# Attention, a token mixer and a gated layer on one core: output weights split earlier, value blocks halved on GpSimd, angle weights loaded last

## The chip, the cores and the metric

The kernel runs on one core of a Trainium2 chip. The core's engines work side by side and meet only at semaphores: TensorE (PE) multiplies matrices, VectorE (DVE), ScalarE (ACT) and GpSimd (POOL) do elementwise work, and SyncE (SP) issues the transfers between the memory (HBM) and the on-chip memory (SBUF). Matrix products are summed in PSUM. The metric is the device time of one execution in microseconds (us); less is better.

## The reference

Three layers follow each other, all in fp32, with B = 2, H = 8, S = 768, D = 64:

```
k_sum = k in blocks of 32, max;   v_sum = v in blocks of 32, mean
scores = [q k^T / 8 inside |i-j| < 16,  q k_sum^T / 8 + log 32];   x = softmax(scores) @ [v, v_sum]
theta = x @ w_theta;   y = w_tok_r @ (x cos theta) + w_tok_i @ (x sin theta);   u = x + y
x = u + relu(u @ w_ch)
h = gelu(x @ w_in);   u, v = halves of h;   v_n = layernorm(v) * g_ln
out = x + (u * (w_sg @ v_n + b_sg)) @ w_out
```

w_theta is the angle weight, w_sg the gate weight and w_out the output weight.

## The kernel before

Outside attention every fp32 product is made of three TensorE products of rounded operands: each operand is split in a high part (rounded to fp32r) and a low part, the remainder (raw minus high), and high x high, high x low and low x high are summed. Names end in `h` and `l`: `woh` and `wol` are the parts of the output weights, whose raw form is `wow`. The high part is made by ScalarE with a copy, the low part by GpSimd or VectorE with a subtraction. Who makes which part, and in what order, is written out by hand for each engine; an engine works its list in order and waits in it.

*Attention* goes over eight pairs of heads. The queries `qs`, keys `kt` and transposed values `vt` of a pair have two buffers, the windowed values `vs` four. `pair_step(pair, more, more2)` stands in each engine's list once per pair i and already works for pairs i+1 and i+2. In step i:

- VectorE finds the maximum of each key block of pair i+2 (`key_max`, L971), scales the value means of pair i+1 (`mean`), scores and masks pair i+1 in two halves (`masked`, L1002, twelve tiles with their maxima `negmax`), divides pair i-1 (`divide`, `normalise`), and sums the value blocks of pair i+2 (`sum_values`, L993: 768 columns to 24).
- GpSimd lays out the key windows (`windows`, L576), spreads the key maxima (`spread_key_max`, L586) and the value means (`spread_vmean`, L595), and makes an eighth of the low angle weights (`lo("att", ...)`, L566).
- ScalarE takes the exponentials (L741), copies the turned probabilities out of PSUM (L750) and makes an eighth of the high angle weights (`hi("att", ...)`, L763).
- TensorE multiplies queries and keys (L1348), turns the probabilities (L1366) and weighs the values (L1385).
- SP loads what pairs i+2 and i+3 need when a buffer is free, and an eighth of `w_att` (131 KB) into one of two buffers `raw`.

Next comes the *angle stage*: `angle(t)` for twelve tiles of 128 tokens. The first one waits until all low angle weights are there (`w_lo`, `JOBS_ATT`). On ScalarE two tile copies, a table load and `w0h`, the high part of the first token weights, stand ahead of the first angle tile.

The token products and the wide products with w_ch and w_in follow. Then come the *seven gate products* (`gate_product`, 0 to 6, 36 matmuls each, L1538 to L1540). They combine halves of the tokens so that seven half-size products do the work of eight; `g_t1` to `g_t4` and `w22` are the combined weights, `g_s1` to `g_s4` and `z22` the combined values, each with its high and low part. VectorE adds each finished product into `acc` (L1229). When a part of `acc` is complete (`PARTS`, five parts: 0, 1, 4 of 1536 columns, 2 of 512 and 3 of 1024), VectorE multiplies it by `gate` (L1235), ScalarE rounds it to `gh` (L906) and GpSimd subtracts to `gl` (L721). The *output product* starts when parts 0, 1 and 2 of `gl` and all of `wol` are there (L1329).

## Time and profile before

| | |
|---|---|
| median of 3 runs | 371.6 us (370.37 to 372.12) |
| the profiled execution | 370.88 us, span 368.9 us |
| TensorE busy | 349.1 us, 95% of the span |
| TensorE weight loads | 307.5 us, 83% |
| VectorE busy | 256.2 us, 69% |
| ScalarE busy | 176.4 us, 48% |
| GpSimd busy | 175.9 us, 48% |
| read from and written to HBM | 28.92 MB and 3.15 MB |

The span runs from the first to the last instruction of one profiled execution, and the shares are of it. They are averages over stages: attention fills the first 59 us, the angle stage goes to about 104, the gate products run from 286 to 333, and the output product ends the kernel. In a row of a timeline the first number is the start in us from the beginning of the span, the second how long the row lasted; `x3` says that three instructions are merged, and the bracket at the end how long the engine had been idle before and what ended that. `L1229` is line 1229 of the kernel before.

### The profile page before, as it was taken

How to read it: one execution, taken by the hardware profiler on the slowest of the kernel's cores; microseconds unless marked ns; L12 is line 12 of the kernel's file. 1: busy time of each engine (PE TensorE's matmuls, PEld its weight loads, DVE VectorE, ACT ScalarE, POOL GpSimd, SP SyncE). 2: the span in 40 equal slices, each digit the busy share in tenths (PEclk: the TensorE clock that was granted, in tenths of full speed). 3: DMA queues.
4: the chain of work that ended last, by engine and by line, in shares of the span. 5: the costliest groups of instructions: out<-in, count | busy, mean ns of one | idle time of the engine just before them, and what ended most of it. 6: DMA issues, size and time to landing. Idle time of an engine off the chain costs nothing.

```text
span 368.9 us, 6229 instructions
## 1 busy us (share of the span) xinstructions
PE 349.1 (95%) x2496; PEld 307.5 (83%) x2496; DVE 256.2 (69%) x477; ACT 176.4 (48%) x279; POOL 175.9 (48%) x101
## 2 busy tenths in 40 slices
PE   7779879999999999999999999999999999979996
PEld 3667667877799999999988888888888999977885
DVE  3889986899779999998523223325993859996222
ACT  1779998799964335460442325136443523322000
POOL 2475733898869000424529984019200045996000
PEclk9989999999999999999999999999999999999999
DMA  7999959000000000300302226000000300001222
GB/s 254 413 404 407 384 184 356 0 1 2 1 2 0 2 0 0 115 0 2 100 0 59 57 57 258 0 0 2 0 0 2 114 0 2 1 0 59 85 108 93
DMA packets 10685, 32.48 MB, mean 88 GB/s; under 512 B 1312, under 2 KB 2592, under 8 KB 9888
## 3 DMA queue, kind: packets, MB, share of 16 engines
q1 hardware_dynamic: 10656, 32.07, 23.6%
q8 instruction: 20, 0.33, 0.4%
q14 instruction: 9, 0.07, 0.1%
HBM read 28.92 MB, written 3.15 MB: 87 GB/s over the span
## 4 chain that ended last, share of the span: by engine, by line
PE 58%; DVE 18%; ACT 10%; POOL 5%; issue 5%; DMA 1%; SPq 0%; DVEq 0%; ACTq 0%
PE ps L1329 38%; PE ps L1470 4%; PE ps L1471 3%; PE ps L1472 3%; POOL gl L721 3%; ACT probs L741 2%; DVE resid L1129 2%; DVE probs L1002 2%; DVE y L1118 2%; PE ps L1540 2%; PE ps L1539 2%; PE ps L1538 2%; POOL wol L727 2%; PE ps L1348 2%; DMA vt<-v_t 1%
## 5 line engine op out<-in xcount | busy, mean ns | idle before, releaser
L741 ACT ACTIVATE probs<-probs,negmax 128x120 f32<-128x120 f32 x96 | 30.3, 385 | 10.0 <-DVE negmax L1002 10.0
L1129 DVE TENSOR_TENSOR resid<-resid,ps 128x384 f32<-128x384 f32 (+3 forms) x28 | 25.2, 945 | 6.7 <-PE ps L1472 6.7
L1192 DVE SCALAR_TENSOR_TENSOR resid<-ps,resid 128x512 f32<-128x512 f32 x12 | 8.3, 692 | 24.1 <-PE ps L1329 24.1
L1470 PE MATMUL ps<-w1h,x 128*128 128x384 f32 x72 | 24.1, 335 | 0.6 <-issue 0.6
L1470 PE MATMUL ps<-w0h,zh 128*128 128x384 f32 x72 | 24.2, 337 | 0.4 <-DVE t1l L1135 0.4
L1201 DVE BATCH_NORM_STATS2 stats<-vraw 128x6 f32<-128x512 f32 x12 | 8.3, 694 | 22.6 <-ACT vraw L912 22.6
L1319 DVE TENSOR_TENSOR resid<-resid,ps 128x512 f32<-128x512 f32 x12 | 8.2, 687 | 21.6 <-PE ps L1329 21.6
L677 POOL TENSOR_TENSOR ul<-resid,uh 128x2048 fp32r<-128x2048 f32 x3 | 14.1, 4704 | 16.6 <-ACT uh L883 16.6
L1229 DVE SCALAR_TENSOR_TENSOR acc<-ps,gln,acc 128x384 f32<-128x384 f32 (+1 forms) x28 | 18.6, 721 | 4.5 <-PE ps L1540 4.5
L692 POOL TENSOR_TENSOR g_t3l<-g_t,g_wh 128x1152 fp32r<-128x1152 f32 x1 | 2.7, 2692 | 39.2 <-ACT g_wh L896 39.2
L1329 PE MATMUL ps<-gh,woh 128*128 128x512 f32 x48 | 18.8, 391 | 2.8 <-POOL gl L721 2.8
L1002 DVE CUSTOM_DVE_ANT_0 probs<-ps,mask 128x120 f32<-128x120 f32 x96 | 20.5, 271 | 1.2 <-PE ps L1348 1.2
L623 POOL TENSOR_TENSOR wi1l<-wi,w1h 128x1152 fp32r<-128x1152 f32 x2 | 5.3, 2688 | 32.3 <-DVE t1l L1135 32.3
L1329 PE MATMUL ps<-wth,xth 128*128 128x512 f32 x48 | 19.8, 413 | 0.9 <-DVE ang L1103 0.6
L1385 PE MATMUL ps<-vs,pt 120*64 120x65 f32 x384 | 15.7, 234 | 4.1 <-DVE x_nat L1024 3.5
L1329 PE MATMUL ps<-wth,xtl 128*128 128x512 f32 x48 | 18.9, 393 | 0.0
L1329 PE MATMUL ps<-wtl,xth 128*128 128x512 f32 x48 | 18.7, 390 | 0.0
L1329 PE MATMUL ps<-uh,wcl 128*128 128x512 f32 x48 | 18.7, 389 | 0.0
L1329 PE MATMUL ps<-ul,wch 128*128 128x512 f32 x48 | 18.7, 389 | 0.0
L1329 PE MATMUL ps<-gl,woh 128*128 128x512 f32 x48 | 18.7, 389 | 0.0
L721 POOL TENSOR_TENSOR gl<-acc,gh 128x1536 fp32r<-128x1536 f32 (+2 forms) x5 | 15.6, 3128 | 6.5 <-ACT gh L906 6.4
L1329 PE MATMUL ps<-uh,wch 128*128 128x512 f32 x48 | 18.7, 389 | 0.0
(212 smaller groups left out, 1174.6 us busy)
## 6 DMA issues: line engine op xcount, KB each, us to landing
vs<-v_win SPq DMA_DIRECT2D x8, 780.0 KB, 8.5
kt<-k_t SPq DMA_DIRECT2D x8, 400.0 KB, 7.0
qs<-q_t SPq DMA_DIRECT2D x8, 384.0 KB, 5.7
vt<-v_t SPq DMA_DIRECT2D x8, 384.0 KB, 6.7
out<-resid SPq DMA_DIRECT2D x12, 256.0 KB, 2.0
t<-w_tokr SPq DMA_DIRECT2D x2, 1152.0 KB, 8.2
raw_in<-w_in SPq DMA_DIRECT2D x8, 256.0 KB, 2.7
g_t<-w_sg SPq DMA_DIRECT2D x3, 576.0 KB, 7.1
```

The lines of the kernel that those rows point to most:

```text
L677: pool.tensor_tensor(wide_chunk(ul, c), wide_chunk(resid, c), wide_chunk(uh, c).bitcast(F32), ALU.subtract).then_inc(ul_done, 1)
L721: pool.tensor_tensor(gate_part(gl, n), summed(n), gate_part(gh, n).bitcast(F32), ALU.subtract).then_inc(gl_done, 1)
L741: last = act.activation(p, p, ACT.Exp, bias=negmax[s][:, j:j + 1], scale=-1.0)
L1002: last = dve.tensor_tensor_reduce(out=probs[s][:, j * COLS:(j + 1) * COLS], in0=scores(h, g)[:, w * COLS:(w + 1) * COLS], in1=mask[:, kind ...
L1129: dve.tensor_tensor(into, into, ps[:, TOK_BANKS[q][n], 0:CH].unsqueeze(1).broadcast_to([P, len(range(first, end, step)), CH]), ALU.add).th ...
L1192: dve.scalar_tensor_tensor(out=wide_tile(resid, k, c), in0=bank_b(k)[:, 0:WIDE], scalar=0.0, in1=wide_tile(resid, k, c), op0=ALU.max, op1= ...
L1229: return dve.scalar_tensor_tensor(out=out, in0=ps[:, SG_BANKS[p][n], 0:CH].unsqueeze(1).broadcast_to([P, count, CH]), scalar=gln[:, n:n + ...
L1329: last = pe.matmul(dst, a, b, start=n == 0, stop=n == len(every) - 1)
L1385: last = pe.matmul(pv(h)[QT * c:QT * c + QT, t, r, :], pt[h][0:COLS, ds(half_of(r, w // GROUP) // QT * GROUP * P + w * QT, QT)], vs[i % V_ ...
L1470: pe.matmul(dst, zh_q[:, z], wh_q[:, w], start=j == 0, stop=False)
L1471: pe.matmul(dst, zh_q[:, z], wl_q[:, w], start=False, stop=False)
L1472: last = pe.matmul(dst, zl_q[:, z], wh_q[:, w], start=False, stop=j == TPB - 1)
```

## The change

Three things are moved, and the semaphore counts are fitted to that.

*Value blocks.* For pairs 2 to 7 GpSimd adds the two halves of each value block (`halve_values`, 384 columns out), right behind the windows of the same pair, and VectorE sums blocks of 16 instead of 32. The load of the next `vt` waits for the halving, not for the sum.

*Angle weights.* `w_att` is loaded by one transfer of 1 MB behind the last pair's values into `wtw`, which lies where `w0h` comes later. GpSimd makes the high parts (`angle_w`, a cast) and the low parts, four of 512 columns each, in its steps 6 and 7. ScalarE no longer has a part in it, but waits for all four low parts before it writes `w0h`.

*Output weights.* ScalarE rounds `woh` during the first gate product and VectorE makes `wol` behind the first sums; before, ScalarE did it behind product 3 and GpSimd behind `z22l`. `g_t2h` gets another place in SBUF, which is free only after product 0. GpSimd takes over `w22l` from VectorE and makes `g_t4l` after `g_s4l` instead of before.

On GpSimd at the end of attention (steps 5 to 7) stood, with `ks` the key windows, `vs` the spread value means and `wtl` the low angle weights:

```order
L576 COPY ks_95<-kt_118 128x12x96 [waits scores_done,k_in1]
L586 COPY ks_95<-kmax_116 128x12x24 [waits scores_done,kmax_found]
L595 COPY vs_98<-vmean_104 24x1560 [waits v_in2,vmean_done]
L566 TENSOR_TENSOR wtl<-raw_71,wth 128x256 [waits angle_w_hi]
L595 COPY vs_99<-vmean_105 24x1560 [waits v_in3,vmean_done]
L566 TENSOR_TENSOR wtl<-raw_70,wth 128x256 [waits angle_w_hi]
L566 TENSOR_TENSOR wtl<-raw_71,wth 128x256 [waits angle_w_hi]
L623 TENSOR_TENSOR w0l<-t_84,w0h 128x1152 [waits tok_w_hi] x2
```

and now stands:

```order
L581 COPY ks_95<-kt_121 128x12x96 [waits scores_done,k_in1]
L616 TENSOR_TENSOR vhalf_118<-vt_101 128x384 [waits vsum_made,vt_in1]
L591 COPY ks_95<-kmax_116 128x12x24 [waits scores_done,kmax_found]
L600 COPY vs_98<-vmean_104 24x1560 [waits v_in2,vmean_done]
L600 COPY vs_99<-vmean_105 24x1560 [waits v_in3,vmean_done]
L607 CAST wth<-wtw 128x512 [waits w_att_in]
L571 TENSOR_TENSOR wtl<-wtw,wth 128x512 [waits angle_w_hi]
```

The halving stands between the two copies into `ks`. The small remainders are gone from the steps, and behind the last value-mean copy the last two rows stand four times in all, ahead of `w0l`.

On SP the transfers there were these (`t`: token weights, `wi`: the others of them):

```order
L464 DMA vs_98<-v_win 128x1560 [waits pv_done]
L464 DMA qs_93<-q_t 128x768 [waits scores_done]
L460 DMA raw_71<-w_att 128x256 [waits w_lo]
L464 DMA vs_99<-v_win 128x1560 [waits pv_done]
L460 DMA raw_70<-w_att 128x256 [waits w_lo]
L460 DMA raw_71<-w_att 128x256 [waits w_lo]
L464 DMA t_84<-w_tokr 128x2304
L464 DMA t_85<-w_tokr 128x2304
L464 DMA wi_86<-w_toki 128x2304 [waits windows_done]
L464 DMA t_87<-w_toki 128x2304 [waits w_lo]
```

and are these:

```order
L467 DMA vs_98<-v_win 128x1560 [waits pv_done]
L467 DMA qs_93<-q_t 128x768 [waits scores_done]
L467 DMA vs_99<-v_win 128x1560 [waits pv_done]
L467 DMA wtw<-w_att 128x2048
L467 DMA t_84<-w_tokr 128x2304
L467 DMA t_85<-w_tokr 128x2304
L467 DMA wi_86<-w_toki 128x2304 [waits kmax_done,windows_done]
L467 DMA t_87<-w_toki 128x2304 [waits w_lo]
```

The one load of all angle weights stands behind the last `vs` and ahead of the token weights.

On GpSimd in the gate products, from the first remainder of product 3's weights to part 1 of `gl`:

```order
L692 TENSOR_TENSOR g_t3l<-g_t_150,g_wh_146 128x1152 [waits g_w_hi,g_t_made]
L692 TENSOR_TENSOR g_t4l<-g_t_151,g_wl_148 128x1152 [waits g_w_hi]
L714 TENSOR_TENSOR g_s4l<-vraw_133,x2h 128x1536 [waits g_z_hi]
L721 TENSOR_TENSOR gl<-acc,gh 128x4x384 [waits gh_done]
L714 TENSOR_TENSOR z22l<-vraw_134,x2h 128x1536 [waits g_z_hi]
L727 TENSOR_TENSOR wol<-wow,woh 128x2048 [waits out_hi]
L721 TENSOR_TENSOR gl<-acc,gh 128x4x384 [waits gh_done]
```

and now:

```order
L716 TENSOR_TENSOR g_t3l<-g_t_153,g_wh_149 128x1152 [waits g_w_hi,g_t_made]
L716 TENSOR_TENSOR w22l<-w_155,g_wl_150 128x1152 [waits g_w_hi,g_t1_made]
L739 TENSOR_TENSOR g_s4l<-vraw_136,x2h 128x1536 [waits g_z_hi]
L716 TENSOR_TENSOR g_t4l<-g_t_154,g_wl_151 128x1152 [waits g_w_hi]
L747 TENSOR_TENSOR gl<-acc,gh 128x4x384 [waits gh_done]
L739 TENSOR_TENSOR z22l<-vraw_137,x2h 128x1536 [waits g_z_hi]
L747 TENSOR_TENSOR gl<-acc,gh 128x4x384 [waits gh_done]
```

`wol` has gone, `w22l` has come, and `g_t4l` stands between `g_s4l` and the first `gl`.

On VectorE at the first gate products, from the combined weight `g_t1` (shown as g_t_157 and g_t_160) to the sum of product 2:

```order
L1272 TENSOR_TENSOR g_t_157<-w_152,g_t_149 128x1152 [waits g_t_made,gate_done,w22_in,late_in]
L1262 TENSOR_TENSOR g_t2l<-g_t_149,g_t2h 128x1152 [waits g_w_hi,g_t1_made]
L1229 SCALAR_TENSOR_TENSOR acc<-ps,gln,bsg 128x2x384 [waits sg_done] x4
L1256 TENSOR_TENSOR g_s1l<-vraw_133,x2h 128x1536 [waits g_z_hi]
L1262 TENSOR_TENSOR g_t1l<-g_t_157,g_wh_145 128x1152 [waits g_w_hi]
L1262 TENSOR_TENSOR w22l<-w_152,g_wl_147 128x1152 [waits g_w_hi]
L1229 SCALAR_TENSOR_TENSOR acc<-ps,gln,acc 128x2x384 [waits sg_used,sg_done] x4
```

and now:

```order
L1293 TENSOR_TENSOR g_t_160<-w_155,g_t_152 128x1152 [waits g_t_made,gate_done,w22_in,late_in]
L1277 TENSOR_TENSOR g_s1l<-vraw_136,x2h 128x1536 [waits g_z_hi]
L1250 SCALAR_TENSOR_TENSOR acc<-ps,gln,bsg 128x2x384 [waits sg_done] x4
L1283 TENSOR_TENSOR g_t2l<-g_t_152,g_t2h 128x1152 [waits g_w_hi,g_t1_made]
L1283 TENSOR_TENSOR g_t1l<-g_t_160,g_wh_148 128x1152 [waits g_w_hi]
L1301 TENSOR_TENSOR wol<-wow,woh 128x2048 [waits out_hi]
L1250 SCALAR_TENSOR_TENSOR acc<-ps,gln,acc 128x2x384 [waits sg_used,sg_done] x4
```

`g_s1l` is now ahead of the first sums and `g_t2l` behind them, and `wol` has taken the place of `w22l`.

The diff, without its context and the new semaphores:

```diff
--- before.py
+++ after.py
@@ -81,2 +81 @@
-W_ATT = KD * DM // 8
-JOBS_ATT, JOBS_IN = 8, 8
+JOBS_ATT, JOBS_IN = 4, 8
@@ -170,0 +170,2 @@
+        vhalf = [at(f"vhalf{s}", 174272 + 1536 * s, S // 2) for s in range(2)]
+        wtw = at("wtw", 69632, KD * DM)
@@ -213 +214 @@
-        g_t2h = at("g_t2h", 4096, SG_W, F32R)
+        g_t2h = at("g_t2h", 20480, SG_W, F32R)
@@ -382 +385 @@
-                return [(wth, wtl, n * W_ATT, W_ATT, 0)]
+                return [(wth, wtl, n * DM, DM, n * DM)]
@@ -390 +393 @@
-            return raw_in[s] if stage in ("in_u", "in_v") else raw[s]
+            return wtw if stage == "att" else raw_in[s] if stage in ("in_u", "in_v") else raw[s]
@@ -499 +501,0 @@
-            load_w(w_att, 0, 0, 0, W_ATT)
@@ -508 +510,4 @@
-                    sp.wait_ge(vsum_made, i + 2)
+                    if i < 1:
+                        sp.wait_ge(vsum_made, i + 2)
+                    else:
+                        sp.wait_ge(vhalf_made, i)
@@ -517,2 +521,0 @@
-                if more:
-                    load_w(w_att, i + 1, i + 1, 1 - s, W_ATT)
@@ -520,0 +524 @@
+            load(wtw[:, :], w_att, 0, w_att_in)
@@ -525,0 +530 @@
+            sp.wait_ge(kmax_done, PAIRS)
@@ -598,0 +604,15 @@
+            def angle_w(n):
+                pool.wait_ge(w_att_in, 16)
+                pool.tensor_copy(rows(wth, n, DM), rows(wtw, n, DM)).then_inc(angle_w_hi, 1)
+            def halve_values(pair):
+                i, s, m = pair
+                pool.wait_ge(vt_in[s], m * 16 + 16)
+                if i >= 4:
+                    pool.wait_ge(vsum_made, i - 1)
+                v = vt[s][:, :].rearrange("p (n two w) -> p n two w", two=2, w=BLOCK // 2)
+                pool.tensor_tensor(vhalf[s][:, :].rearrange("p (n w) -> p n w", w=BLOCK // 2),
+                                   v[:, :, 0, :], v[:, :, 1, :], ALU.add).then_inc(vhalf_made, 1)
@@ -612,0 +633 @@
+                    halve_values((i + 2, s, m + 1))
@@ -616 +637,4 @@
-                lo("att", i, i, s)
+                if i >= PAIRS - 2:
+                    for n in range(2 * (i - PAIRS + 2), 2 * (i - PAIRS + 2) + 2):
+                        angle_w(n)
+                        lo("att", n, n, s)
@@ -710 +734,2 @@
-            gate_w_lo(g_t4l, g_t4, g_wl[1], 7)
+            pool.wait_ge(g_t1_made, 1)
+            gate_w_lo(w22l, w22, g_wl[0], 5)
@@ -717,0 +743 @@
+            gate_w_lo(g_t4l, g_t4, g_wl[1], 7)
@@ -726,2 +751,0 @@
-            pool.wait_ge(out_hi, 1)
-            pool.tensor_tensor(wol[:, :], wow[:, :], woh[:, :].bitcast(F32), ALU.subtract).then_inc(out_lo, 1)
@@ -759,7 +782,0 @@
-            def hi(stage, n, job, s, m):
-                act.wait_ge(w_loaded[s], m * 16 + 16)
-                for high, _, first, cols, at_raw in pieces(stage, n):
-                    last = act.activation(high[:, ds(first, cols)], raw[s][:, at_raw:at_raw + cols], ACT.Copy)
-                last.then_inc(angle_w_hi, 1)
@@ -783 +799,0 @@
-                hi("att", i, i, pair[1], pair[2])
@@ -811,0 +828 @@
+                    act.wait_ge(w_lo, JOBS_ATT)
@@ -877 +894 @@
-                act.wait_ge(w_loaded[n % 2], (J_IN + n) // 2 * 16 + 16)
+                act.wait_ge(w_loaded[n % 2], n // 2 * 16 + 16)
@@ -941,2 +957,0 @@
-            act.wait_ge(g_t_made, 2)
-            gate_w(g_t2h, g_t2)
@@ -943,0 +959,2 @@
+            act.wait_ge(out_in, 16)
+            act.activation(woh[:, :], wow[:, :], ACT.Copy).then_inc(out_hi, 1)
@@ -944,0 +962,2 @@
+            act.wait_ge(g_t_made, 2)
+            gate_w(g_t2h, g_t2)
@@ -955,2 +973,0 @@
-            act.wait_ge(out_in, 16)
-            act.activation(woh[:, :], wow[:, :], ACT.Copy).then_inc(out_hi, 1)
@@ -990,2 +1007,5 @@
-                dve.wait_ge(vt_in[s], m * 16 + 16)
-                if i >= 2:
+                if i < 2:
+                    dve.wait_ge(vt_in[s], m * 16 + 16)
+                    parts, width = vt[s], BLOCK
+                else:
+                    dve.wait_ge(vhalf_made, i - 1)
@@ -993 +1013,2 @@
-                dve.tensor_reduce(vsum[s][:, :], vt[s][:, :].rearrange("p (n w) -> p n w", w=BLOCK),
+                    parts, width = vhalf[s], BLOCK // 2
+                dve.tensor_reduce(vsum[s][:, :], parts[:, :].rearrange("p (n w) -> p n w", w=width),
@@ -1273,2 +1294 @@
-            dve.wait_ge(g_t1_made, 1)
-            gate_w_lo(g_t2l, g_t2, g_t2h, 3)
+            strip_lo(g_s1l, g_s1, 2, 5)
@@ -1277 +1297,2 @@
-            strip_lo(g_s1l, g_s1, 2, 5)
+            dve.wait_ge(g_t1_made, 1)
+            gate_w_lo(g_t2l, g_t2, g_t2h, 3)
@@ -1279 +1300,2 @@
-            gate_w_lo(w22l, w22, g_wl[0], 5)
+            dve.wait_ge(out_hi, 1)
+            dve.tensor_tensor(wol[:, :], wow[:, :], woh[:, :].bitcast(F32), ALU.subtract).then_inc(out_lo, 1)
@@ -1561 +1583 @@
-            pe.wait_ge(g_w_dve, 3)
+            pe.wait_ge(g_w_lo, 4)
@@ -1564 +1586 @@
-            pe.wait_ge(g_w_lo, 4)
+            pe.wait_ge(g_w_lo, 5)
@@ -1620 +1642 @@
-        "w_att": weight_pieces(moe_w_theta, KD, JOBS_ATT),
+        "w_att": weight_pieces(moe_w_theta, KD, 1),
```

## Rows read from the trace of the kernel before

**Rows 1.** Busy time by stretch: us, then each engine, clock, DMA share, GB/s.
```profile
37.58:43.31 5.73, 4.81 (x125) 3.94 (x121) 5.66 (x32) 5.35 (x17) 3.61 (x5) 1.00 1.04 404
43.31:49.05 5.74, 4.67 (x125) 3.80 (x121) 5.67 (x33) 5.36 (x17) 3.62 (x5) 1.00 0.48 183
...
286.11:332.81 46.70, 43.95 (x254) 43.66 (x252) 41.05 (x40) 16.84 (x14) 28.18 (x9) 1.00 0.07 23
```

**Rows 2.** Timeline of VectorE, attention: start, us, operation, idle before.
```profile
20.16 0.95 DVE L971 TENSOR_REDUCE kmax<-kt 128x24 f32<-128x768 f32 x1 [1.62 <-DMA kt<-k_t]
...
40.77 0.94 DVE L993 TENSOR_REDUCE vsum<-vt 128x24 f32<-128x768 f32 x1
41.63 0.27 DVE L1002 CUSTOM_DVE_ANT_0 probs<-ps,mask 128x120 f32<-128x120 f32 x1
```

**Rows 3.** Timeline of TensorE, end of attention.
```profile
59.41 0.50 PE L1329 MATMUL ps<-wth,xth 128*128 128x512 f32 x1 [0.20 <-POOL wtl L566]
```

**Rows 4.** Timeline of GpSimd, end of attention.
```profile
49.38 1.47 POOL L595 COPY vs<-vmean 24x1560 f32<-24x1560 f32 x1
...
58.62 0.74 POOL L566 TENSOR_TENSOR wtl<-raw,wth 128x256 fp32r<-128x256 f32 x1 [3.88 <-ACT wth L763]
```

**Rows 5.** Timeline of TensorE, start of the output product.
```profile
332.81 0.47 PE L1329 MATMUL ps<-gh,woh 128*128 128x512 f32 x1 [2.75 <-POOL gl L721]
```

**Rows 6.** Timeline of VectorE, gate products.
```profile
300.39 1.02 DVE L1229 SCALAR_TENSOR_TENSOR acc<-ps,gln,acc 128x768 f32<-128x768 f32 x1 [2.60 <-PE ps L1540]
...
308.35 3.47 DVE L1235 TENSOR_TENSOR acc<-acc,gate 128x1536 f32<-128x1536 f32 x1
...
319.77 2.28 DVE L1235 TENSOR_TENSOR acc<-acc,gate 128x1536 f32<-128x1536 f32 x1
321.97 1.66 DVE L1229 SCALAR_TENSOR_TENSOR acc<-ps,gln,acc 128x384 f32<-128x384 f32 x3
...
324.50 7.02 DVE L1235 TENSOR_TENSOR acc<-acc,gate 128x512 f32<-128x512 f32 x2
```

**Rows 7.** Groups of VectorE by shape: busy us, mean ns of one.
```profile
L993 DVE TENSOR_REDUCE vsum<-vt 128x24 f32<-128x768 f32 x8 | 7.5, 942 | 2.9 <-DMA vt<-v_t 2.9
...
L1129 DVE TENSOR_TENSOR resid<-resid,ps 128x384 f32<-128x384 f32 x12 | 6.0, 545 | 1.0 <-PE ps L1472 1.0
...
L1185 DVE TENSOR_TENSOR wcl<-wcw,wch 128x2048 fp32r<-128x2048 f32 x1 | 2.3, 2293 | 1.4 <-ACT wch L874 1.4
```

**Rows 8.** Timeline of GpSimd, gate products.
```profile
306.70 3.51 POOL L714 TENSOR_TENSOR g_s4l<-vraw,x2h 128x1536 fp32r<-128x1536 f32 x1 [1.25 <-ACT x2h L902]
...
320.40 6.14 POOL L727 TENSOR_TENSOR wol<-wow,woh 128x2048 fp32r<-128x2048 f32 x1
326.50 8.59 POOL L721 TENSOR_TENSOR gl<-acc,gh 128x1536 fp32r<-128x1536 f32 x3
```

**Rows 9.** Groups of GpSimd by shape.
```profile
L634 POOL TENSOR_TENSOR zi<-zi,x_nat 128x512 f32<-128x512 f32 x12 | 15.6, 1301 | 2.7 <-ACT zi L798 2.6
...
L576 POOL COPY ks<-kt 128x1152 f32<-128x1152 f32 x8 | 9.2, 1144 | 6.5 <-DMA kt<-k_t 6.5
```

**Rows 10.** Timeline of ScalarE, attention and start of the angle stage.
```profile
42.38 0.41 ACT L763 ACTIVATE wth<-raw 128x256 fp32r<-128x256 f32 x1
42.96 0.97 ACT L741 ACTIVATE probs<-probs,negmax 128x120 f32<-128x120 f32 x3 [0.18 <-DVE negmax L1002]
...
59.88 1.28 ACT L828 ACT_TABLE_LOAD   x1
```

**Rows 11.** DMA issues: KB each, median us to landing.
```profile
wow<-w_out SPq DMA_DIRECT2D x1, 1024.0 KB, 4.9
```

**Rows 12.** Timeline of ScalarE, gate products.
```profile
313.26 1.90 ACT L956 ACTIVATE woh<-wow 128x2048 fp32r<-128x2048 f32 x1
```

**Rows 13.** Busy time by stretch, where the granted clock falls.
```profile
21.00:23.60 2.60, 0.57 (x14) 0.47 (x14) 2.53 (x18) 2.05 (x8) 2.06 (x4) 1.00 1.06 402
23.60:28.30 4.70, 4.70 (x89) 3.91 (x90) 4.64 (x28) 3.94 (x11) 3.24 (x4) 0.64 1.02 397
```

More of the change, by code:

```diff
@@ L239, in build @@
         windows_done = sem("windows_done")
+        vhalf_made = sem("vhalf_made")
         vsum_made = sem("vsum_made")
+        w_att_in = sem("w_att_in")
         vmean_done = sem("vmean_done")
@@ L940, in _ @@
             act.wait_ge(gate_done, NWIDE * KD)
+            gate_strip(2, g_s1)
+            act.wait_ge(out_in, 16)
+            act.activation(woh[:, :], wow[:, :], ACT.Copy).then_inc(out_hi, 1)
+            act.wait_ge(sg_done, KD)
             act.wait_ge(g_t_made, 2)
             gate_w(g_t2h, g_t2)
-            gate_strip(2, g_s1)
-            act.wait_ge(sg_done, KD)
             act.wait_ge(g_t1_made, 1)
@@ L1272, in _ @@
             dve.tensor_tensor(g_t1[:, :], w22[:, :], g_t2[:, :], ALU.subtract).then_inc(g_t1_made, 1)
+            strip_lo(g_s1l, g_s1, 2, 5)
+            for n in range(KD):
+                first_sums(n)
             dve.wait_ge(g_t1_made, 1)
             gate_w_lo(g_t2l, g_t2, g_t2h, 3)
-            for n in range(KD):
-                first_sums(n)
-            strip_lo(g_s1l, g_s1, 2, 5)
             gate_w_lo(g_t1l, g_t1, g_wh[0], 4)
-            gate_w_lo(w22l, w22, g_wl[0], 5)
+            dve.wait_ge(out_hi, 1)
+            dve.tensor_tensor(wol[:, :], wow[:, :], woh[:, :].bitcast(F32), ALU.subtract).then_inc(out_lo, 1)
             for n in range(KD):
```

## The prediction

> **What bounds the kernel now.** I read the busy time by stage first. In one pair of attention, 37.58 to 43.31 us, VectorE is busy 5.66 of 5.73 us, ScalarE 5.35, TensorE 4.81, GpSimd 3.61 [rows 1]: attention is bound by VectorE. From 286.11 to 332.81 us, the seven gate products, TensorE is busy 43.95 of 46.70 us [rows 1], so at most 2.75 us can be won there. The stages between are untouched and I take them as one block that shifts with its start.
>
> Then VectorE's timeline. The sum of the value blocks (vsum) starts at 40.77, the next score group at 41.63 [rows 2]: 0.86 us per pair, with VectorE back to back around it. Five of the six sums that change lie in this run, steps 1 to 5, from 20.16 us. The other one (pair 2) lies before VectorE's wait of 1.62 us for the keys of pair 3 [rows 2] and is worth nothing.
>
> At the end of attention TensorE starts the first angle product at 59.41 after waiting 0.20 us for GpSimd's last weight remainder [rows 3, 4]: its own work was done at 59.21. Two things have to be early for the angle stage: TensorE and GpSimd.
>
> Last the tail of the gate products. TensorE waits 2.75 us, to 332.81, for gl, the remainder of the gated values [rows 5]. On VectorE the multiplications by gate take 3.47 and 2.28 us for 1536 columns and together 7.02 us for 512 + 1024 columns [rows 6], although a subtraction over 2048 columns takes 2.29 us alone [rows 7]. The slow ones all overlap GpSimd: the one at 308.35 lasts until 311.82, which is 1.6 us after g_s4l ends at 306.70 + 3.51 = 310.21; the one at 319.77 ends 1.6 us after z22l makes way for wol at 320.40; and wol, which should take some 4.7 us at g_s4l's rate, takes 6.14, the 1.6 us of that multiplication more [rows 6, 8]. So two-input operations on the two engines take turns, whole instructions at a time, and each time GpSimd ended with its next instruction ready (320.4, 326.5) the waiting VectorE went first. Those with one input in PSUM don't wait: the sum at 300.39 takes its usual 1.02 us beside GpSimd's g_t3l [rows 6].
>
> **The change, part by part.**
>
> *Halved value blocks.* The reduction goes from 768 to 384 input columns. No row shows a 384-column one. Lower bound of the saving: nothing, if the cost were per output (24 as before). Upper: half of 942 ns. The nearest rows are operations with 384 columns at 545 ns [rows 7] against 942: 0.40 us less. I take 0.40, five times: 2.0 us. GpSimd pays: one two-input addition over 384 columns. That takes 1301 ns for 512 columns [rows 9], so about 1.0 us; per pair it then does 3.61 - 0.74 (the weight remainder, [rows 4]) + 1.0 = 3.9 us in a new period of 5.33. It runs ahead: its window copy needs only keys and old scores, and it no longer waits for ScalarE's rounding, so the halving of pair i+2 ends some 2 us before VectorE asks. Behind it on GpSimd the key-maximum copy is queued, and the query-key product and SP's next key load wait for that. In step 0, the only place where it may come late, the halving of pair 2 pushes that copy back by about 1 us, and VectorE's 1.62 us wait for the next keys [rows 2] covers it. Uncovered, it would cost 1 us once.
>
> Can the others follow 5.33 us? ScalarE was busy 5.35 [rows 1] and waited for VectorE's maxima, 0.18 us after the rounding of wth alone [rows 10]; it loses that rounding, 0.41 us [rows 10], and so keeps 5.33 - 4.94, about 0.4 us a pair. TensorE stays at 4.8. Each pair loads 128 partitions of 1560 + 800 + 768 + 768 fp32, 1.99 MB, which at the 404 GB/s of the row is 4.9 us. The DMA engines were already full (share 1.04) and are 0.48 full in the next step [rows 1], so they finish at about 46 us; the 131 KB pieces of w_att no longer stand in between. One of them (131 KB / 404 GB/s) stood ahead of the keys waited for at 20.16: 0.3 us more. Attention gains 2.3 us on VectorE.
>
> *Angle weights last, on GpSimd.* SP issues the 1 MB load right behind the last v_win load. All pair data are through 2.0 to 2.3 us earlier than 46, that is at about 44; 1.05 MB more take 2.6, and with some 1 to 2 us of latency the weights land at about 48. GpSimd's last value-mean copy moves from 49.38 [rows 4] to 47.1 and ends at 48.5. Then four casts of 512 columns and four subtractions at 1.27 (1.30 [rows 9] less overlap). The cast has no row. From below: the one-input copy, 1144 ns for 1152 columns [rows 9], by columns 0.51. From above: the two-input price, 1.30. I take 0.6, the copy's rate with a start cost, since GpSimd writes fp32r in its subtractions at the same rate as fp32. 4 x 1.93 = 7.7: ready at 56.2. TensorE is ready at 59.21 - 2.3 = 56.9. So GpSimd is hidden with 0.7 us to spare, and the angle stage starts 59.41 - 56.95 = 2.45 us earlier; ScalarE's new wait before w0h comes after a table load that ends at 61.16 [rows 10] - 2.4, later than 56.2: nothing.
>
> The Trainium skill (GPSIMD Engine Reference, section 3.1) gives 769 ns for 512 elements in a tight GpSimd loop. By that page's figure the last remainder would be ready at 56.7, still ahead of TensorE, and the sum would stand.
>
> *Output weights split early.* The load is issued when the gate's wide product ends, 286.3, and takes 4.9 us to land [rows 11]: 291.2. ScalarE rounds woh in 1.90 us [rows 12] to 293.1, then g_t2h in 1.2 to 294.3, VectorE makes g_t2l in 1.4 to 295.7 and g_t1l to 297.0 (its 2.29 for 2048 columns [rows 7] scaled). The seven products take 43.95 / 7 = 6.28 us each, so product 2 starts at 298.7: hidden by 3 us. wol costs VectorE 2.29, from 297.0 to 299.3, before its sum at 300.39, which followed 2.60 us of idling [rows 6]. GpSimd starts no work before 300: no turn-taking. So the move costs nothing and takes 6.14 us off GpSimd. But g_t4l moves behind g_s4l. Followed with turns, a 1536-column operation at 3.5 us on GpSimd and 1.65 on VectorE: g_s4l ends 310.2; multiplication 0 to 311.85 as before; g_t4l (2.65) to 314.5; gl 0 to 318.0; z22l to 321.5, before product 6 needs it at 323.8; multiplication 1 waits for it and ends 323.15 (was 322.05); the four sums of product 5 end 325.35; gl 1 has started at 324.7, after ScalarE's rounding of 1.5 us, and ends 328.2; multiplications 2 and 3 to 328.8 and 329.9; gl 2 waits for the latter and ends 331.1. TensorE starts at 331.2 instead of 332.81: 1.6 us. What is late next is still gl; product 6 ends at 330.06.
>
> Sum: 2.4 + 1.6 = 4.0. The profiled execution took 370.88 (span 368.9), so 366.9. The three runs have their median at 371.6, 0.7 above it; put against that it is 367.6. I take the middle, 367.2.
>
> **Rivals.** *The cast at the two-input price.* 4 x (1.27 + 1.27) = 10.2 from 48.5 is 58.7; the angle stage gains 0.7, together 2.3: 368.9 on the same footing. (370.88 - 2.3, plus the 0.35 by which I stand above the profiled execution). For: GpSimd's operations that write fp32r are all at 2.5 ns a column. Against: those have two inputs, and its copies with one input are more than twice as fast per column [rows 9].
>
> *GpSimd wins the turn at 310.2.* g_t4l goes first, multiplication 0 ends 314.5 instead of 311.85, the sums of products 3 and 4 come 2.65 later and product 5, which needs the banks of product 4 at 286.11 + 5 x 6.28 = 317.5, stalls about 2.5; the whole gate gain is gone: 2.5 in all, 368.7. Against: both turns seen in the rows went to VectorE. The Trainium skill (SBUF — State Buffer, "Who interferes with whom") says that the one that issues first gets the shared ports for its whole instruction; by that rule VectorE, waiting since 308.4, goes first, as the two turns show.
>
> *Attention doesn't follow VectorE.* ScalarE's, TensorE's or the DMA's chain sets in at 5.5 to 5.6: half of the 2.0 is lost, 368.2.
>
> *Slower than before.* The one mechanism: the cast to fp32r on GpSimd is no copy but a slow conversion. All of w_lo stands behind it, and TensorE, w0h and the load of t4 behind that. TensorE starts at 48.5 + 4 (c + 1.27); the gain of 1.6 at the gate is spent at 61.0, that is c above 1.85 us, 3.6 ns a column. At c = 3 it would be 65.6, a loss of 6.2 less the 1.6: 370.88 + 0.35 + 4.6 = 375.8. GpSimd's two-input subtraction takes 2.5 ns a column [rows 9], and it writes fp32r at that rate.
>
> *Low clock.* After TensorE had worked 0.57 of 2.60 us (21.00 to 23.60), its granted clock was 0.64 for the next 4.7 us, between the full 2.4 GHz and 1.2 GHz [rows 13]. What it cost is inside the steps counted here. The spell can go or fall elsewhere: 0.3 us either way, in the range.
>
> **How the numbers follow.** Forecast 0.60; cast at the two-input price 0.12; turn lost 0.10; attention not following 0.12; slow conversion 0.06. The forecast's own range is 366.2 to 368.2 (0.40 per sum uncertain by 0.1, turns by 0.3, reference by 0.35). To hold 8 in 10 it takes in the three middle cases: 366.0 to 369.3. A measurement of this kernel can tell about 0.5%, 1.9 us: below 369.7 is faster. Faster 0.87, within 0.08, slower 0.05.
>
> **What would show it.** Vsum near 0.54 us and a VectorE period near 5.33; GpSimd's casts near 0.6 us and the first angle product near 56.9 with no wait for wtl (a wait there is the second rival or the slow one); wol on VectorE between 296 and 300; multiplication 0 ending near 309.4 on the new clock with g_t4l behind it; TensorE's wait before the output product near 1.2 us. I am wrong if the period stays above 5.5, if TensorE waits for GpSimd at the angle product, or if product 5 stalls.

## The result, and the profile after

The changed kernel took 366.72 us in the median of four executions (366.04 to 369.16) beside 371.86 for the kernel before; the ratio is 0.9876, with a 95% interval of 0.984 to 0.9911. It was run twice more for the experiments: 367.34 and 367.70 in the median of six, ratios 0.9906 (0.9879 to 0.9933) and 0.9888 (0.9863 to 0.9913). All 16 executions together have their median at 367.4, 4.2 us below the 371.6 of before.

The profiled execution took 366.04 us (span 364.2), against 370.88 (368.9) before. Two pairs of attention and the seven gate products, busy time by stretch, columns as in [rows 1]:

```profile
25.20:30.60 5.40, 4.84 (x128) 4.00 (x129) 5.33 (x33) 5.31 (x16) 4.53 (x6) 1.00 1.03 411
36.00:41.30 5.30, 4.67 (x127) 3.85 (x125) 5.23 (x32) 5.04 (x15) 4.41 (x5) 1.00 1.03 394
283.31:328.20 44.89, 43.95 (x253) 43.65 (x252) 40.39 (x40) 16.83 (x14) 25.09 (x9) 1.00 0.07 24
```

VectorE's timeline, sums and key maxima of two steps, which answers to [rows 2]:

```profile
19.78 0.95 DVE L988 TENSOR_REDUCE kmax<-kt 128x24 f32<-128x768 f32 x1 [2.72 <-DMA kt<-k_t]
22.98 0.54 DVE L1014 TENSOR_REDUCE vsum<-vhalf 128x24 f32<-128x384 f32 x1
25.12 0.94 DVE L988 TENSOR_REDUCE kmax<-kt 128x24 f32<-128x768 f32 x1
28.32 0.54 DVE L1014 TENSOR_REDUCE vsum<-vhalf 128x24 f32<-128x384 f32 x1
```

The sum is 0.54 us, the maxima are 5.34 us apart, and VectorE is still busy throughout. The DMA share of 1.03 in both stretches says that the transfers fill their engines there, which is what the experiments below come back to. The end of attention, GpSimd's timeline and then TensorE's (answers to [rows 3, 4]):

```profile
46.84 1.48 POOL L600 COPY vs<-vmean 24x1560 f32<-24x1560 f32 x1 [2.86 <-DVE vmean L999]
48.28 0.60 POOL L607 CAST wth<-wtw 128x512 fp32r<-128x512 f32 x1
...
54.71 1.28 POOL L571 TENSOR_TENSOR wtl<-wtw,wth 128x512 fp32r<-128x512 f32 x1
```

```profile
54.77 1.89 PE L1407 MATMUL ps<-vs,pt 120*64 120x65 f32 x48
56.59 0.50 PE L1351 MATMUL ps<-wth,xth 128*128 128x512 f32 x1
```

The last remainder is there at 55.99, and the first angle product starts at 56.59 with no wait: 2.82 us earlier than before. Everything up to the gate products is shifted by that. In the gate tail, VectorE's, GpSimd's and TensorE's timelines ([rows 5, 6, 8]):

```profile
294.05 2.29 DVE L1301 TENSOR_TENSOR wol<-wow,woh 128x2048 fp32r<-128x2048 f32 x1
305.56 3.48 DVE L1256 TENSOR_TENSOR acc<-acc,gate 128x1536 f32<-128x1536 f32 x1
```

```profile
303.91 3.51 POOL L739 TENSOR_TENSOR g_s4l<-vraw,x2h 128x1536 fp32r<-128x1536 f32 x1 [1.24 <-ACT x2h L919]
307.38 4.20 POOL L716 TENSOR_TENSOR g_t4l<-g_t,g_wl 128x1152 fp32r<-128x1152 f32 x1
321.73 3.51 POOL L747 TENSOR_TENSOR gl<-acc,gh 128x1536 fp32r<-128x1536 f32 x1 [3.22 <-ACT gh L923]
326.53 3.95 POOL L747 TENSOR_TENSOR gl<-acc,gh 128x512 fp32r<-128x512 f32 x2 [1.29 <-ACT gh L923]
```

```profile
328.20 0.47 PE L1351 MATMUL ps<-gh,woh 128*128 128x512 f32 x1 [0.94 <-POOL gl L747]
```

VectorE went first at the turn behind `g_s4l` (303.91 + 3.51 = 307.42): its multiplication, which had begun at 305.56, ends 1.6 us after that, and `g_t4l` on GpSimd takes 4.20 us instead of the 2.68 that it took before the change. The wait ahead of the output product is 0.94 us instead of 2.75: 1.8 more, 4.6 in all at this point.

### The profile page after: what moved, and what is told of

Same layout as the page of the kernel before. It is cut to its first block, busy times and chain, and to the rows that moved or that the text cites. A ratio compares the mean times of both kernels' runs of the same rounds, so it can differ in the third digit from the quotient of the medians.

```text
span 364.2 us, 6226 instructions
## 1 busy us (share of the span) xinstructions
PE 347.4 (95%) x2496; PEld 306.1 (84%) x2496; DVE 253.2 (70%) x477; ACT 173.7 (48%) x271; POOL 180.5 (50%) x107
## 4 chain that ended last, share of the span: by engine, by line
PE 59%; DVE 21%; ACT 7%; issue 6%; DMA 4%; POOL 2%; SPq 1%; DVEq 0%; ACTq 0%; POOLq 0%
PE ps L1351 38%; DMA vs<-v_win 4%; PE ps L1492 4%; PE ps L1493 3%; PE ps L1494 3%; DVE acc L1256 3%; DVE acc L1250 3%; DVE resid L1150 2%; DVE y L1139 2%; PE ps L1562 2%; PE ps L1560 2%; PE ps L1561 2%; PE ps L1407 2%; DVE zr L1134 1%; PE ps L1370 1%
## 5 line engine op out<-in xcount | busy, mean ns | idle before, releaser
L1351 PE MATMUL ps<-gh,wol 128*128 128x512 f32 x48 | 18.7, 389 | 0.0
L1351 PE MATMUL ps<-wvh,x2h 128*128 128x512 f32 x48 | 18.7, 389 | 0.0
```

Of the source, the lines that this page charges most:

```text
L1351: last = pe.matmul(dst, a, b, start=n == 0, stop=n == len(every) - 1)
```

## The experiments

For each profiled execution two numbers are used: when the first angle product starts (what attention gave), and how long it is from there to the output product (what the gate part gave; the stages between are the same).

| kernel | first angle product | from there to the output product | median, ratio to before (95%) |
|---|---|---|---|
| before | 59.41 | 273.40 | |
| changed | 56.59 | 271.61 | 366.72, 0.9876 |
| e1, gate part alone | 59.41 | 271.64 | 368.76, 0.9931 (0.9911 to 0.995) |
| e2, attention part alone | 59.45 | 273.39 | 370.35, 0.996 (0.9933 to 0.9987) |
| e3, halving alone | 61.96 | 273.31 | 371.21, 0.9989 (0.9965 to 1.0012) |
| e4, late angle weights alone | 59.24 | 273.41 | 370.82, 0.9984 (0.996 to 1.0008) |
| e5, changed again | 59.25 | 271.64 | 367.34, 0.9906 |
| e6, second part of gl on VectorE | 59.46 | 270.44 | 367.79, 0.9897 (0.986 to 0.9934) |
| e7, g_t4l ahead of g_s4l | 60.63 | 272.14 | 368.70, 0.9925 (0.9892 to 0.9958) |
| e8, casts twice | 61.60 | 271.62 | 369.06, 0.9941 (0.9912 to 0.9971) |
| e9, less v_win | 56.09 | 271.64 | 366.06, 0.9842 (0.9812 to 0.9872) |
| e10, held weight load | 56.73 | 271.62 | 366.36, 0.9851 (0.9818 to 0.9885) |
| e11, e6 and e10 together | 58.36 | 270.53 | 367.14, 0.9874 (0.985 to 0.9898) |
| e12, changed, third time | 58.16 | 271.62 | 367.70, 0.9888 |

The second number is the same within 0.1 us for kernels with the same gate part. The first is not: the changed kernel alone has 56.59, 59.25 and 58.16.

**The two parts, each alone.** e1 is the kernel before with these lines moved (GpSimd, ScalarE, VectorE) and `g_s1l`, `g_t2l` and `g_t2h` as in the changed kernel, e2 the changed kernel with all of them moved back:

```
-gate_w_lo(g_t4l, ...); late_z_lo(g_s4l, ...)            -wol = wow - woh, behind z22l
+gate_w_lo(w22l, ...); late_z_lo(g_s4l, ...); gate_w_lo(g_t4l, ...)
-woh = wow, behind gated_hi(0)        +woh = wow, behind gate_strip(2, g_s1)
-gate_w_lo(w22l, ...)                 +wol = wow - woh, behind gate_w_lo(g_t1l, ...)
```

> The kernel before with the gate part of the change alone: output weights split early, w22l on GpSimd, g_t4l behind g_s4l; attention and angle weights as before. Theory (the two parts are independent and add): the angle stage starts at 59.4 as before, TensorE's wait for gl ahead of the output product falls from 2.75 to about 0.9 us as in the changed kernel, the time falls by 1.6 to 1.9 us. Rival (the tail's gain depends on what attention left, or is given back at the end by the output product): less than 0.8 us.

> The changed kernel with the gate part undone: halved value blocks and late angle weights rounded by GpSimd stay. Theory (parts add): first angle product near 56.6 as in the changed kernel, a wait of about 2.75 us ahead of the output product as before, 2.8 us less than the kernel before. Rival (the stages between soak up part of an earlier start): the output product starts less than 2 us earlier.

TensorE in the gate part alone:

```profile
331.05 0.47 PE L1350 MATMUL ps<-gh,woh 128*128 128x512 f32 x1 [0.94 <-POOL gl L742]
```

The output product starts 1.76 us earlier than before, as the theory had it, and the rival (less than 0.8 us) falls. The medians say 2.9 (1.9 to 3.3), more than the profile shows. Attention alone was missed: its time falls by 1.3 us only (0.5 to 2.5), and in its profile the first angle product is not early at all, though VectorE's last sum is at 44.27 as in the changed kernel (44.32). What lies between is on TensorE:

```profile
38.91 0.43 PE L1369 MATMUL ps<-ks,qs 64*64 64x120 f32 x5 [1.39 <-issue]
50.16 0.51 PE L1387 MATMUL ps<-ident,probs 64*120 64x64 f32 x11 [1.09 <-issue]
```

"issue" means that TensorE waited for nothing that the profile names; such a wait is called a stand here. The granted clock was 0.50 from 52 to 58 us, soon behind the second one, and 1.00 behind the first.

**The two edits of attention.** e3 adds the first pair of lines to the kernel before (the next `vt` load then waits for the halving, as in the change), e4 the second:

```
+vhalf = vt[first half of block] + vt[second half]      (GpSimd)
+vsum = sum(vhalf), 384 columns                         (VectorE, pairs 2 to 7)

-load_w(w_att, i + 1, ...), one per pair; wth by ScalarE
+load(wtw, w_att) behind all pairs; wth by GpSimd in its last two steps
```

> The kernel before with the halving alone: w_att still comes in eight pieces and ScalarE rounds them, one per pair. Theory: vsum 0.54 us; the first weight piece stands ahead of the keys again, so VectorE's wait near 20 us is 0.3 to 0.4 us later than in the changed kernel. ScalarE keeps its rounding of 0.41 us; it was busy 5.35 us per pair before, so the period is 5.35 to 5.45 and not clearly above: first angle product at 57.1 to 57.8, 1.6 to 2.3 us less than the kernel before. Rival (ScalarE or the DMA becomes the bound, so that the late angle weights are what makes the halving pay): period 5.55 or more, gain under 1.2 us.

> The kernel before with the late angle weights alone: one transfer behind the pairs, rounded on GpSimd; the value sums stay over 768 columns on VectorE. Theory: the period stays 5.73 us (VectorE bounds it, ScalarE's relief is worth nothing); keys of pair 3 come 0.3 to 0.4 us earlier and the wait of 0.2 us for the last remainder goes; with GpSimd's last value-mean copy near 49.0 its last remainder is ready near 58.1, TensorE at 58.6 to 58.9: gain 0.5 to 0.8 us. Rival (ScalarE held VectorE back through the maxima, and its relief is a part of the gain): period 5.6 or less, gain 1.2 us or more.

With the halving alone VectorE's period was 5.33 to 5.34 for three pairs, so ScalarE can carry its rounding and the rival falls. VectorE's wait for the keys near 20 us ended at 19.39, earlier than in the changed kernel (19.78) and not later, as the theory had it. Then the keys came 0.43 us late once (`[0.43 <-DMA kt<-k_t]` at 35.90), and TensorE stood:

```profile
42.52 0.84 PE L1375 MATMUL ps<-ks,qs 64*64 64x120 f32 x22
46.07 0.56 PE L1375 MATMUL ps<-ks,qs 64*64 64x120 f32 x2 [2.71 <-issue]
```

TensorE, VectorE and the clock in that stretch and behind it:

```profile
44.00:46.00 2.00, 0.00 (x0) 0.00 (x0) 0.98 (x2) 0.59 (x3) 1.76 (x2) 0.99 0.68 259
46.00:52.00 6.00, 5.93 (x85) 4.74 (x86) 3.06 (x25) 3.29 (x9) 1.67 (x2) 0.50 0.21 53
336.00:340.00 4.00, 4.00 (x12) 3.12 (x11) 3.18 (x3) 0.81 (x1) 1.54 (x1) 0.57 0.01 4
```

First nothing runs on TensorE, then it is busy at half clock and VectorE waits for it. This execution, 374.89 us, is the slowest of the twelve of e3, so it lost more than a usual one. The median is no different from before: neither theory had that. The late angle weights alone keep the period of 5.73, so the rival falls, and do not stand; they gain 0.17 us at the first angle product instead of the 0.5 to 0.8 expected, the wtl wait that is gone. The keys were not earlier (20.27).

The last row is another thing: behind the wait of 2.75 us ahead of the output product the clock was 0.57 for 4 us, and from there to the end took 37.7 us (373.0 less 335.27) instead of 36.1 (368.9 less 332.81). One of the four profiles with a wait of 2.75 us shows this, that slowest one, and none of the ten with a wait under 1 us. It is hardly what e1 gained beyond 1.8 us: over all executions of that series the mean granted clock was 0.9898 before and 0.9905 in e1, and among the 35 of before a hundredth of clock went with 1.2 us, which makes about 0.1 us. What gave the rest stays open.

**The changed kernel again, and what TensorE stands for.**

> The changed kernel again, unchanged, for its spread beside the two parts measured alone (gate part alone 368.76 us, attention part alone 370.35, before 371.63; all medians). Theory (the parts add, 2.9 + 1.3 = 4.2 us): median 367.4, and the spread of the attention part alone, 367.7 to 372.0, shows again in the changed kernel, because a spell of low TensorE clock costs more where TensorE has less slack beside VectorE. Rival (four runs of the changed kernel so far have given its true median): 366.7 and a spread of under 3 us.

The median, 367.34, is the theory's; the spread, 2.9 us, is not the 4.3 us of attention alone. And it is not a low clock that comes first in the profile, as the theory's reason had it, but a stand:

```profile
42.03 0.84 PE L1370 MATMUL ps<-ks,qs 64*64 64x120 f32 x22
44.96 0.52 PE L1370 MATMUL ps<-ks,qs 64*64 64x120 f32 x2 [2.09 <-issue]
```

It is the place of e3, after 22 of the same 24 matmuls. Counted from the start of the trace, every stand of over 1 us comes behind 1217, 1473 or 1729 matmuls and weight loads, in all kernels: these places are 256 instructions apart, as if TensorE's list came in blocks. The DMA view has two queues of kind "instruction"; one moves 16 KB at a time, seven or eight times in attention. In e5, from 42.50 to 42.75 us (packets, MB, share of the 16 DMA engines):

```profile
q1 hardware_dynamic: 21, 0.10, 100.8%
q8 instruction: 1, 0.02, 26.9%
```

Read in steps of 0.25 us, its fourth and fifth transfer came here:

| kernel | 4th | 5th | TensorE stood | until |
|---|---|---|---|---|
| before | 36.5 | 41.75 | no | |
| gate part alone | 36.25 | 42.0 | no | |
| late angle weights alone | 37.0 | 42.0 | no | |
| changed | 35.0 | 39.75 | no | |
| changed, e5 | 35.25 | 42.5 | 2.09 | 44.96 |
| changed, e12 | 36.25 | 40.25 | 1.81 | 38.88 |
| attention part alone | 36.25 | 40.25 | 1.39 | 38.91 |
| halving alone | 35.5 | 43.25 | 2.71 | 46.07 |
| gl on VectorE, e6 | 35.25 | 42.5 | 2.36 | 45.19 |
| g_t4l early, e7 | 35.0 | 42.5 | 2.00 | 45.12 |
| casts twice, e8 | 37.5 | 44.0 | 1.45 | 46.65 |
| less v_win, e9 | 33.0 | 37.5 | no | |
| held load, e10 | 35.0 | 40.5 | no | |
| both, e11 | 36.5 | 40.5 | 1.54 | 39.13 |

(Waits on "issue" below 0.5 us are left out.) Each stand ends 2.5 to 2.8 us after one of these transfers (44.96 less 42.5; 38.88 less 36.25), also the two of 1.1 us that end near 50 and 53 us (in e2 and e8, transfers at 47.5 and 50.5). That makes a condition. In the kernel before the place after 22 matmuls is reached at about 45.1 (this product starts at 44.39), and 41.75 + 2.6 is 44.4: in time by 0.7. With the halved sums TensorE is there at 42.5 to 43.5 where nothing has held it up by more than 0.5 us or so; a transfer at 39.75 is in time, one at 42.5 costs 2 us, and in e5 the low clock behind it another one (its last sum is 0.37 us earlier than that of the first profile, its first angle product 2.66 later). Of the eight profiles with halved sums and neither smaller nor held loads seven had a stand, of the three with whole sums none.

The Trainium skill (Runtime: NRT & Kernel Launch, "Instruction fetch mechanics") says that an engine gets its instructions in blocks of 16 KiB over a DMA queue of its own, and calls the cost of a block mostly hidden. The size agrees with the transfers here; hidden they were not in seven of these eight profiles, in which the data filled the DMA engines: 1.1 to 2.7 us a time.

**Does the data hold the transfer up?** Either the loads are made smaller, or those behind the last pair's are held back (the angle weights, `t2` and `t3`: 3.4 MB, not 2.2 as the expectation has it):

```
 load_v(i), i >= 5:   columns 0 to 389 of 1560
```

> The changed kernel with the window loads of v (v_win) of the last three pairs cut to a quarter of their columns, 195 KB instead of 780 KB each; the last three pairs then compute with stale values, so the output is not the reference's. In the profiled executions of all kernels with halved value blocks but one, TensorE stood 1.4 to 2.7 us in one place, the query-key product near 43 to 45 us, for nothing that the profile names, until 2.3 to 2.7 us after a 16 KB instruction transfer that came at 42.5 to 44.0; in the first profile of the changed kernel that transfer came at 39.75 and TensorE did not stand. Theory (the instruction transfer is queued behind the data, which fills the DMA engines, and TensorE, now 2.2 us ahead of the kernel before, reaches the end of its instructions first): with 0.6 MB less per pair the transfer comes at 40.5 or earlier, the stand goes, first angle product 56.4 to 57.0, median 365 to 366.3 and a spread under 2 us. Rival (the transfer is asked for too late whatever the DMA engines carry): the stand of about 2 us near 43 us and the start near 59.3 stay, median 367.3.

```
 over_pairs(sp, step)
+sp.wait_ge(kmax_found, PAIRS)
 load(wtw[:, :], w_att, 0, w_att_in)
```

> The changed kernel with one wait added on SyncE: the 1 MB load of the angle weights, and the loads of t2 and t3 behind it, wait for the last pair's key maximum (about 41.7 us) instead of being issued at 39 to 40 us. Nothing is queued behind the wait but loads that are needed later. Theory (it is these 2.2 MB in the queues that hold up the instruction transfer): the transfer comes before 41 us, TensorE does not stand near 43 us, the weights still land by 47.5, median 366 or less. Rival (the loads of the last pairs alone are enough to hold it up, as the kernel with the halving alone suggests, where it came at 43.25 with no such load ahead): the stand stays at 1.5 to 2.7 us, median 367.3 as the changed kernel.

TensorE in e9, then in e10, with no stand in the same product:

```profile
41.90 0.85 PE L1376 MATMUL ps<-ks,qs 64*64 64x120 f32 x24
42.88 0.56 PE L1394 MATMUL ps<-ident,probs 64*120 64x64 f32 x12
```

```profile
42.44 0.88 PE L1371 MATMUL ps<-ks,qs 64*64 64x120 f32 x24
43.41 0.57 PE L1389 MATMUL ps<-ident,probs 64*120 64x64 f32 x12
```

With less data the fourth and fifth transfer come at 33.0 and 37.5, earlier than in any other profile, the stand is gone, and six executions lie within 1.74 us (365.56 to 367.30): the theory holds, with a median of 366.06 between its bounds (and the first angle product at 56.09, 0.3 us below its 56.4), and the rival falls. It can be read more directly. From the matmul with which TensorE enters a block (counted by 256 as above) to the start of the next block's transfer, the fifth one, it was 2.4 us in the first profile of the changed kernel, 4.9 in e5, 5.0 in e6 and e7, 5.5 in e3, and 0.6 in e9. Near 56 us in e9, where the DMA share had been 0.02 for 2 us, it was 0.7. TensorE was at the same place of its list each time, and what differed was what the DMA engines had to carry. So the data delay the transfer. How often a whole execution is hit can't be read from one profile a kernel, and the changed kernel wasn't run beside e9.

The held load looked as good (five of six within 1.3 us, its fifth transfer at 40.5), though its median, 366.36, missed the theory's 366, and the weights came at 48.9 instead of 47.5, so that GpSimd waited 0.62 us for them. Its profile is one draw, and the next run took the gain back.

**Turns of VectorE and GpSimd.** On GpSimd:

```
+gate_w_lo(g_t4l, g_t4, g_wl[1], 7)
 late_z_lo(g_s4l, g_s4, 0, 6)
-gate_w_lo(g_t4l, g_t4, g_wl[1], 7)
```

> The changed kernel with g_t4l put back ahead of g_s4l on GpSimd, everything else as changed. Theory (two-input operations of VectorE and GpSimd take turns, whole instructions): g_s4l runs from 305.3 to 308.8 instead of 303.9 to 307.4, so multiplication 0 on VectorE ends near 310.5 instead of 309.0 although it starts at the same time; the sums behind it come 1.4 us later, TensorE waits up to 1.2 us ahead of product 5, and the output product starts 0.5 to 1.2 us later. Rival (the two engines share a port in proportion and do not lock each other out): multiplication 0 ends within 0.4 us of where it did, and nothing moves.

VectorE, then GpSimd:

```profile
309.66 4.83 DVE L1256 TENSOR_TENSOR acc<-acc,gate 128x1536 f32<-128x1536 f32 x1
```

```profile
306.70 2.71 POOL L716 TENSOR_TENSOR g_t4l<-g_t,g_wl 128x1152 fp32r<-128x1152 f32 x1
309.34 3.53 POOL L740 TENSOR_TENSOR g_s4l<-vraw,x2h 128x1536 fp32r<-128x1536 f32 x1
```

The same multiplication takes 4.83 us instead of 3.48 and ends 1.6 us after g_s4l (312.87 to 314.49), as it did before the change. TensorE waits 0.88 us for its sums at product 5, and the output product is 0.5 us later (272.14 against 271.64): the theory's numbers, and the rival falls. The Trainium skill (SBUF — State Buffer, "Who interferes with whom") calls the port pair that VectorE and GpSimd share an exclusive lock. These rows agree: the wait is for the whole of g_s4l.

**The cast.** Each of the four casts made twice:

```
+pool.tensor_copy(rows(wth, n, DM), rows(wtw, n, DM))
 pool.tensor_copy(rows(wth, n, DM), rows(wtw, n, DM))
```

> The changed kernel with each of GpSimd's four casts of angle weights made twice. The second of each reads and writes what the first did. Theory (a cast takes 0.60 us plus under 0.1 us for the next start; GpSimd's last remainder was ready 0.6 us before TensorE asked for it): last remainder ready near 58.6 instead of 56.0, first angle product near 58.7 with a wait of 2.0 to 2.3 us for wtl, time 1.9 to 2.2 us more than the changed kernel. Rival (the lost time is taken up by waits of later stages): the output product starts less than 1 us later.

```profile
51.16 0.61 POOL L608 CAST wth<-wtw 128x512 fp32r<-128x512 f32 x1
51.83 0.61 POOL L610 CAST wth<-wtw 128x512 fp32r<-128x512 f32 x1
...
60.28 1.27 POOL L572 TENSOR_TENSOR wtl<-wtw,wth 128x512 fp32r<-128x512 f32 x1
```

Its busy times and clock early in attention:

```profile
25.00:28.00 3.00, 3.00 (x48) 2.23 (x46) 2.52 (x12) 1.27 (x5) 2.48 (x3) 0.50 1.01 398
```

Four more casts at 0.67 us, 2.7 in all, and a wait of 1.19 us for wtl instead of the 2.0 to 2.3 expected, because TensorE itself was late. It stood twice (1.45 and 1.13 us), and ahead of that its clock had been 0.50 from 25 to 28 us: VectorE waited for it and one step took 6.84 us instead of 5.34. The price of a cast is confirmed, and the median is 1.7 us above that of e5. How much slack there was can't be read from this execution.

**A better version?** The second part of gl on VectorE:

```
-for n in range(1, len(PARTS)):   (GpSimd)
+for n in range(2, len(PARTS)):
 apply_gate(3)                    (VectorE)
+gl part 1 = summed(1) - gh part 1
```

> The changed kernel with the second part of gl (1536 columns) computed by VectorE, behind the multiplications of parts 2 and 3, instead of by GpSimd. In the changed kernel TensorE waits 0.94 us for gl ahead of the output product. Theory (GpSimd's row of gl pieces is what is late): VectorE ends its piece near 325.6, GpSimd has only two short pieces left, the wait falls to 0.2 us or less, time 0.7 to 0.9 us less than the changed kernel. Rival (the piece on VectorE takes the time of the sums of the last gate product, and with it the last multiplication and the last piece of gl come late): the wait moves into the output product and the gain is under 0.3 us or negative.

```profile
326.79 2.85 DVE L1333 TENSOR_TENSOR gl<-acc,gh 128x1536 fp32r<-128x1536 f32 x1
```

The wait is gone, and the stretch to the output product is 1.2 us shorter, a little over the forecast; nothing is given back later. The median doesn't show it (367.79 beside 367.34 for the changed kernel on the same chip), since the stands spread both by 3 to 4.6 us.

> The two edits that each helped, together: the load of the angle weights held back to the last pair's key maximum, and the second part of gl on VectorE. Theory (they are in different stages and add): first angle product 56.4 to 56.9 with no stand of TensorE near 43 us in the profiled execution, no wait ahead of the output product, which starts near 327.2; median 365.2, 1.1 us under the version with the held load alone, 2 us under the changed kernel on the same chip. Rival (the stand comes back in many executions and the held load only had a good draw of six): median 366.5 or more and a spread over 3 us.

> The changed kernel a third time, as the measure for the version beside it on the same chip. Theory (in most of its executions the instruction transfer comes late and TensorE stands about 2 us): median 367 to 367.6, spread near 3 us. Rival (the earlier series was a bad draw): median 366.3 or less.

```profile
36.76 0.83 PE L1375 MATMUL ps<-ks,qs 64*64 64x120 f32 x19
39.13 0.43 PE L1375 MATMUL ps<-ks,qs 64*64 64x120 f32 x5 [1.54 <-issue]
```

For the two together the theory was wrong (367.14, not 365.2). The rival had the median (366.5 or more) but not the spread (1.9 us, not over 3). The stretch to the output product was as short as in e6. The fifth transfer was in time again (40.5), but now the fourth was late (36.5), ahead of the held load: holding it back cures one place of several. The changed kernel's third median, 367.70, is at the upper end of its theory's 367 to 367.6, with a spread of 2.7 us, and the rival of a bad draw falls. 367.14 beside 367.70 on the same chip is within the spread of either. No version beats the changed kernel beyond doubt; e6's 1.2 us are shown in the trace alone.

## Why the prediction was right, and where not

- *Halved sums.* A sum took 0.54 us and the period was 5.34, against 0.54 and 5.33 forecast. VectorE gained 2.6 us against 2.3; step 2, stretched by 0.2 us before, was not stretched now.
- *Keys.* They were 0.38 us earlier in the first profile against 0.3. The size was right by luck and the reason wrong: with the 131 KB pieces still there and the sums halved (e3) they came 0.77 us earlier, without the pieces and with whole sums (e4) 0.11 us later. In all, they came at 20.16 to 20.27 in the three kernels with whole sums and at 18.95 to 20.24 in those with halved ones. What the halving does to them is open.
- *Cast and GpSimd's chain.* A cast took 0.60 us, the last remainder was ready at 55.99 against 56.2, and TensorE started at 56.59 without a wait against 56.9. The 1.93 us for a cast and a subtraction were 0.06 more than the two terms named, 0.6 and 1.27; the trace has 7.7 us for four, as the sum had. With this both rivals on the cast fall. The Trainium skill's 769 ns for 512 elements (GPSIMD Engine Reference, section 3.1) would have been too dear by 0.17 us a cast.
- *Output weights.* wol at 294.05, which is 296.9 counted as before the change (297.0 forecast), costs nothing. The turns went as followed, and the rival in which GpSimd wins one falls: multiplication 0 ends at 309.0 (309.4). The wait left is 0.94 us against 1.2; the gain 1.8 against 1.6.
- *The step that failed* is "Can the others follow 5.33 us?", in its path to TensorE. It counted ScalarE's work, TensorE's work and the data of the DMA engines, and left out that TensorE's instructions come through the same full DMA engines. "TensorE stays at 4.8" was right for the work and wrong for the time: in two of three profiles of the changed kernel it stood 1.8 and 2.1 us.
- *The rival "attention doesn't follow VectorE"* had the place, but a wrong mechanism and price: the period stays 5.34, and it is one stand of some 2 us with a low clock behind it. The loss is 1.6 us (58.16 less 56.59) to 2.7 us (59.25), not 1.0.
- *The low clock* was given 0.3 us either way. Behind the stand of e5 about 1 us more was lost while TensorE was busy without a pause (46 to 50 us), and in e8 it stretched a step by 1.5 us before TensorE had stood at all: this term was mis-sized.

The forecast of 367.2 against 367.4 over 16 executions is so near partly by luck, as two errors cancel: attention gave less by the medians (alone 1.3 us instead of 2.4), the gate part more (alone 2.9 instead of 1.6). Why the latter gave over 1 us more than its trace shows stays open.

## What to carry to other kernels

When the bound engine of a stage gets faster while the DMA engines are full, look at the stage's other stream too: TensorE's long, written-out list came over the same DMA engines here, and how early it came decided whether the gain arrived. Take a second and third profile before believing one: here one number (start of a stage to start of the next) was steady to 0.1 us and the other spread by 2.7. Two-input operations on VectorE and GpSimd are best planned as turns, in the order in which they become ready.

## What was not expected of the hardware

- TensorE stood 1.1 to 2.7 us for its instructions, each time until 2.5 to 2.8 us after a 16 KB transfer of the instruction queue, at places 256 matmuls and weight loads apart. Such a transfer started 0.6 to 0.7 us after TensorE had entered the block before in e9, where the DMA engines had less or nothing to do, and up to 5.5 us after it where they were full (e3).
- Behind most stands the granted clock fell to 0.50, half of 2.4 GHz; in e5 it averaged 0.50 from 46 to 48 and 0.89 from 48 to 50 us. Behind that of 1.39 us in e2 and the two of e8 it stayed at 1.00. What a low clock cost while VectorE bounded the stage differed: nothing in the first profile (0.58 from 20 to 24 us), 0.2 us in the kernel before, 1.5 us in e8.
- A cast of 128x512 from fp32 to fp32r on GpSimd takes 0.60 us, less than half of a two-input subtraction of that size (1.28).
